# Attention, routed experts and a gated layer on one core: scatters in succession, rows turned by VectorE, masks in quarters

## The chip, the core and the metric

The kernel runs on one core of a Trainium2 chip. The metric is the device time of one execution in microseconds (us). TensorE (PE) multiplies matrices into PSUM; VectorE (DVE), ScalarE (ACT) and GpSimd (POOL) work on tiles; SyncE (SP) does nothing but issue DMAs here. ACT and POOL issue DMAs too. PEld is TensorE's loading of weights.

## What is computed

The reference, cut to what matters:

```python
# attention: q, k, v (4, 8, 576, 64), causal window of 64
s = where(mask, q @ k.T / 8, -1e9);  x = softmax(s) @ v        # 2304 rows of 512
# routed layer: 8 experts, two per row
z = x @ w_gate + log1p(exp(x @ w_noise)) * noise
w, e = softmax of the top 2 of z
y[row] = sum over the two e of  w * (relu(x @ w1[e]) @ w2[e])
# last layer, 512 -> 2048 -> 512
h = y @ w_in;  out = (h * clip(h + 3, 0, 6) / 6) @ w_out
```

All arrays are float32. Each large product is made of three passes (high by high, low by high, high by low), so weights and rows are split into a high and a low half first: POOL splits the weights (`split_hi`, `split_lo`), ScalarE and VectorE the rows.

## The kernel before

**Attention.** The 2304 rows are 18 tiles of 128. `iteration(T)` of each engine handles several tiles at different stages; on TensorE tiles 4 to 15 run in a hardware loop of three rounds of four. `scores` (L1613) first writes the mask into PSUM as a product with the identity: in the loop one 128x128 product of 512 columns for each half of the heads (L1627, masks prepared by POOL in `masks_in`), outside it four 64x64 quarters (L1634); then come 32 products of 64x128 (L1649). Then TensorE turns the scaled scores, multiplies with v, turns the result and computes the gate's logits.

**Routing.** VectorE routes rows in five lots of 3 or 4 tiles. When a lot's slots are known (L1293), POOL scatters its rows with two indirect DMAs per tile (L807) from `x_cur` to `x_sorted` in DRAM, one region per expert. `keep_x` (L825) copies a normalised tile to `x_cur`; VectorE's `normalise` may write tile T only when tile T - 4 is kept. Expert 0 starts on the rows of the first three lots. The third lot is the one that its start waits for: POOL's order there is

```python
first_there(c)
for n in range(2 * LOTS[FIRST_LOT][1]):
    scatter(LOTS[FIRST_LOT][0] + n // 2, n % 2)
    if n < PIECES: split_hi(0, c, PIECES, n, n + 1)
    else: split_lo(0, c, c + 1, PIECES, n - PIECES, n - PIECES + 1)
    if n % 4 == 3: keep_x(kept); kept += 1
keep_x(kept)
```

with c = 3, the fourth of eight chunks of expert 0's weights. After that ACT loads three blocks of `x_in` (L984), TensorE turns them (L1788), ScalarE and VectorE split them, and the first product (L1804) starts.

**Experts.** For each of eight experts, two parts (the second of 256 rows) of eight units: 12 products into the hidden layer (`hidden`, L1804), 12 out of it (`project`, L1822). ScalarE takes the relu of a unit as high half (L1035), VectorE the low half (L1350). Rows of the next expert are loaded by ACT in four quarters (`load_quads`, L993) and turned in 32x32 blocks by VectorE (L1338); results are turned by VectorE (L1373) and stored by ACT in four quarters (`store_y`, L1049). Expert 0 stores its first part at unit 1 of its second part. SP loads the weights into a ring of four stages, each when the splits have freed a stage. SP writes zeros to `y_sorted` in four DMAs (L589), two of them at the end of attention.

**Last layer.** Rows are taken in six groups of three tiles. POOL gathers each tile's two rows of y (L901, into `ya` and `yb`), VectorE mixes them (`mix`, L1384 and L1386, into `yb`), TensorE turns the mixed tile with four 128x128 transposes (`transpose_x2`, L1867), ScalarE and VectorE split it into `x2s` (L1056, L1393). This is done one group ahead; the first group's tiles are turned in the last expert's second part, at units 5, 6 and 7 (`LAST_AT`), those of later groups at units 5, 8 and 11 of the group before (`X2_AT`). A group has 16 units c: `hidden2` (12 products, L1922), VectorE's chain `g_chain` (L1531, L1533, ScalarE's L1154, L1537), and `project2` (9 products, L1938), which takes the chain's result of the unit before. SP loads w_in and w_out; the first four chunks of w_out go out as soon as the splits of w_in free the stages, within the last expert.

## Time and profile before

| what | value |
|---|---|
| median of 3 runs | 975.36 us (972.03 to 975.81) |
| the profiled execution | 974.75 us |
| its span | 972.2 us |
| mean granted TensorE clock | 0.991 |
| PE busy, share of the span | 97% |
| PEld, DVE, ACT, POOL busy | 90%, 45%, 24%, 45% |
| HBM read, written | 75.44 MB, 37.62 MB |

The span runs from the first to the last instruction of the trace. Times in rows are us from its start unless marked ns. A row of a timeline gives start, duration, engine, line, operation, tiles, count and, in brackets, the idle time in front and what ended it. PEclk 1.00 is 2.4 GHz, 0.50 is 1.2 GHz.

### The profile page before, as it was taken

The numbers are of one execution on the slowest core, as the hardware profiler recorded it, in microseconds if no ns is written. First come the engines' busy times: TensorE is split into PE (matmuls) and PEld (weight loads), VectorE is DVE, ScalarE is ACT, GpSimd is POOL, SyncE is SP. The second block draws the span as 40 slices with busy tenths as digits, with TensorE's granted clock in tenths as the row PEclk, the third lists the DMA queues.
The fourth block names the chain that finished last, engine by engine and source line by source line (L and its number), as shares of the span: only waits on it lengthen the run. The fifth ranks groups of instructions, "written<-read, shape, count | busy, mean of one in ns | idle before, by whom it ended". The sixth has DMA issues, their size and how long they took to land.

```text
span 972.2 us, 19158 instructions
## 1 busy us (share of the span) xinstructions
PE 944.6 (97%) x7544; PEld 879.2 (90%) x7544; DVE 440.5 (45%) x963; ACT 228.6 (24%) x549; POOL 433.2 (45%) x379
## 2 busy tenths in 40 slices
PE   6999879999999999999999999999999999999998
PEld 5777679999999999999999989889989989998997
DVE  3577755444333333232324465455455355354433
ACT  4767622111111111111111121211111111111111
POOL 4166686997777777776849255001001001000000
PEclk9999979999999999999999999999999999999999
DMA  9789967967484848484634451111101001000000
GB/s 180 163 185 249 282 213 245 269 155 217 109 215 110 216 110 217 110 219 96 182 80 123 115 174 44 37 35 31 51 22 43 33 22 43 33 1 1 33 1 32
DMA packets 151245, 114.13 MB, mean 117 GB/s; under 512 B 65776, under 2 KB 128272, under 8 KB 151168
## 3 DMA queue, kind: packets, MB, share of 16 engines
q1 hardware_dynamic: 103968, 74.28, 28.8%
q10 hardware_dynamic: 41376, 19.90, 9.4%
q0 software_dynamic: 5824, 18.91, 5.9%
q8 instruction: 50, 0.82, 0.4%
q14 instruction: 27, 0.22, 0.1%
HBM read 75.44 MB, written 37.62 MB: 116 GB/s over the span
## 4 chain that ended last, share of the span: by engine, by line
PE 87%; SPq 4%; DMA 3%; issue 2%; POOL 2%; DVE 1%; ACTq 1%; ACT 0%; DVEq 0%
PE PS L1822 21%; PE PS L1938 21%; PE PS L1804 20%; PE PS L1922 20%; SPq L566 2%; SPq L544 1%; PE PS L1686 1%; DMA k_later<-in_k_dram 1%; POOL x_sorted L807 1%; ACTq L1049 1%; PE PS L1867 1%; DMA y_sorted<-y_sb 1%; PE PS L1601 1%; PE PS L1665 1%; PE PS L1649 1%
## 5 line engine op out<-in xcount | busy, mean ns | idle before, releaser
L1822 PE MATMUL PS<-hs_room,W 128*128 128x256 f32 (+6 forms) x1536 | 227.2, 298 | 1.6 <-DVE hs_room L1350 1.6
L1804 PE MATMUL PS<-xs,W 128*128 128x256 f32 (+6 forms) x1536 | 227.8, 299 | 0.0
L1938 PE MATMUL PS<-W,gs 128*128 128x512 f32 x864 | 217.0, 395 | 1.4 <-DVE gs L1537 1.4
L1922 PE MATMUL PS<-x2s,W 128*128 128x384 f32 x1152 | 216.6, 337 | 0.0
L1822 PEld LDWEIGHTS PS<-hs_room,W 128*128 128x128 f32 x1536 | 214.1, 189 | 1.9 <-DVE hs_room L1350 1.8
L1804 PEld LDWEIGHTS PS<-xs,W 128*128 128x128 f32 x1536 | 215.0, 189 | 0.4 <-issue 0.4
L1922 PEld LDWEIGHTS PS<-x2s,W 128*128 128x128 f32 x1152 | 201.2, 188 | 7.2
L1938 PEld LDWEIGHTS PS<-W,gs 128*128 128x128 f32 x864 | 161.2, 188 | 32.3 <-issue 2.1
L1350 DVE SCALAR_TENSOR_TENSOR hs_room<-PS,hs_room 128x256 fp32r<-128x256 f32 (+6 forms) x128 | 59.5, 465 | 227.7 <-ACT hs_room L1035 227.7
L1035 ACT ACTIVATE hs_room<-PS 128x256 fp32r<-128x256 f32 (+6 forms) x128 | 53.2, 416 | 340.4 <-PE PS L1804 310.5
L768 POOL TENSOR_TENSOR W<-stage,ones_f 128x1024 fp32r<-128x1024 f32 (+1 forms) x56 | 85.9, 1540 | 85.2 <-PE PS L1822 78.6
L1154 ACT ACTIVATE gs<-PS 128x384 fp32r<-128x384 f32 x96 | 47.2, 492 | 306.6 <-DVE PS L1533 306.6
L901 POOL DMA_INDIRECT ya<-y_sorted,slot x18 | 17.2, 958 | 221.6 <-PE PS L1867 196.3
L1531 DVE TENSOR_SCALAR hc<-PS 128x384 f32<-128x384 f32 x96 | 53.5, 557 | 132.2 <-PE PS L1922 132.2
L785 POOL TENSOR_TENSOR W<-stage,W 128x1024 fp32r<-128x1024 f32 (+1 forms) x56 | 107.6, 1929 | 3.4
L1537 DVE SCALAR_TENSOR_TENSOR gs<-PS,gs 128x384 fp32r<-128x384 f32 x96 | 53.6, 558 | 60.1 <-ACT gs L1154 60.0
L779 POOL TENSOR_TENSOR W<-stage,W 128x512 fp32r<-128x512 f32 (+1 forms) x64 | 79.0, 1256 | 2.4
L762 POOL TENSOR_TENSOR W<-stage,ones_f 128x512 fp32r<-128x512 f32 (+1 forms) x64 | 65.8, 1049 | 0.0
L1533 DVE SCALAR_TENSOR_TENSOR PS<-hc,PS 128x384 f32<-128x384 f32 x96 | 53.9, 562 | 3.3
L807 POOL DMA_INDIRECT x_sorted<-x_cur,slot_cur x36 | 36.1, 1001 | 18.5 <-issue 14.1
L951 ACT ACTIVATE probs<-PS,negmax 128x128 f32<-128x128 f32 x144 | 39.4, 406 | 0.0
L1373 DVE STREAM_TRANSPOSE y_sb<-PS 128x256 f32<-128x256 f32 (+4 forms) x64 | 26.2, 466 | 19.1 <-PE PS L1822 19.0
(157 smaller groups left out, 613.3 us busy)
## 6 DMA issues: line engine op xcount, KB each, us to landing
stage<-in_moe_w_dram SPq DMA_DIRECT2D x36, 512.0 KB, 4.8
stage<-in_moe_w_dram SPq DMA_DIRECT2D x112, 128.0 KB, 3.2
x_sorted<-zeros SPq DMA_DIRECT2D x7, 1280.0 KB, 6.6
out_dram<-o_sb SPq DMA_DIRECT2D x18, 256.0 KB, 2.1
vD<-in_v_dram SPq DMA_DIRECT2D x68, 64.0 KB, 2.9
y_sorted<-y_sb ACTq DMA_DIRECT2D x32, 128.0 KB, 2.4
stage<-in_moe_w_in_dram SPq DMA_DIRECT2D x8, 512.0 KB, 4.9
stage<-in_moe_w_out_dram SPq DMA_DIRECT2D x8, 512.0 KB, 3.7
```

Source lines behind the costliest of these rows:

```text
L762: last = nc.gpsimd.tensor_tensor(w2_piece(chunk_at(parity, c, 0), i, pieces, True), w2_piece(stage[:, c % STAGES, :], i, pieces, False), o ...
L768: last = nc.gpsimd.tensor_tensor(chunk_at(parity, c, 0)[:, at], stage[:, c % STAGES, at], ones_f[:].broadcast_to([P, n]), ALU.mult)
L779: last = nc.gpsimd.tensor_tensor(w2_piece(chunk_at(parity, c, 1), i, pieces, True), w2_piece(stage[:, c % STAGES, :], i, pieces, False), w ...
L785: last = nc.gpsimd.tensor_tensor(chunk_at(parity, c, 1)[:, at], stage[:, c % STAGES, at], chunk_at(parity, c, 0)[:, at].bitcast(F32), ALU. ...
L1350: nc.vector.scalar_tensor_tensor(hs[:, c % 2, 1, 0:n], HP_[:, c % 2, 0:n], 0.0, hs[:, c % 2, 0, 0:n].bitcast(F32), ALU.max, ALU.subtract). ...
L1531: nc.vector.tensor_scalar(hc[:, c % 2], h, 3.0, 0.0, ALU.add, ALU.max).then_inc(hc_done, 1)
L1533: nc.vector.scalar_tensor_tensor(G6[:, c % 2], hc[:, c % 2], 6.0, h, ALU.min, ALU.mult).then_inc(g6_done, 1)
L1537: nc.vector.scalar_tensor_tensor(gs[:, c % 2, 1], G6[:, c % 2], 1.0 / 6.0, gs[:, c % 2, 0].bitcast(F32), ALU.mult, ALU.subtract).then_inc( ...
L1804: last = nc.tensor.matmul(HP_[:, c % 2, 0:n], W[:, par, 0, b, at:at + P], xs[part][:, a, kd, 0:n], start=start, stop=(kd == KD - 1 and (a, ...
L1822: last = nc.tensor.matmul(y_bank(part, m)[:, 0:n], W[:, par, 1, b, at:at + P], hs[:, c % 2, a, 0:n], start=(c == 0 and (a, b) == PASSES[0] ...
L1922: last = nc.tensor.matmul(H2P[:, c % 2, :], W[:, 0, kd // 2, b, at:at + P], x2s[par][:, a, kd, :], start=first, stop=(kd == KD - 1 and (a, ...
L1938: last = nc.tensor.matmul(OP[:, tt, :], gs[:, c % 2, a, tt * P:(tt + 1) * P], W[:, 1, c // FC, b, at:at + DM], start=(c == 0 and (a, b) == ...
```

## The change

- Masks: quarters in the loop too. Three of the eight quarters of a round differ between rounds; they lie in `masks_at`, written by POOL at first and by VectorE twice in the loop. The large `masks_in` goes.
- Third lot: the eight pieces of the split come first, then the eight scatters in succession, then three copies to `x_cur`.
- One of the three first loads of `x_in` is issued by SP, the others by ACT.
- Zeros of y: one DMA of 640 rows behind expert 1's first loads, in place of four DMAs of 1536 rows in all.
- Expert 0's first part is stored at unit 5 of the second part, not at 1.
- w_in is loaded in four quarters per chunk, its rows in the order that 32x32 turns give. w_out's first chunk waits for the last expert's first store.
- Mixed tiles 3 to 17: mixed at units 4, 7, 10; stored by SP to `x2_rows` in DRAM and loaded back in four quarters into `ya`; turned by VectorE at units 7, 10, 13 into `yb`; split at units 8, 11, 14 from there. Tiles 0 to 2 are still turned by TensorE, and their second mixing step is four instructions that write `ya` in the new order.
- Gathers wait for the split of the tile three before, not for its transposes.

```diff
-    X2_AT = (5, 8, 11)
+    MIX_IN = (4, 7, 10)
+    TURN_IN = (7, 10, 13)
+    X2_IN = (8, 11, 14)
...
+            wait_sent(sp, 0, FIRST_LOT)
+            for j in range(1, PARTS[0][1], 2):
+                sp.dma_start(x_in[0:block_rows(0, j), j], x_sorted[block_row(0, j):block_row(0, j) + block_rows(0, j), :])\
+                    .then_inc(x_loaded[j], 16)
...
             load_expert(1, 1, 0, QCH - BESIDE)
-            for n in range(len(ZERO_AT), ZERO_PARTS):
-                zero_y(n)
+            zero_y()
...
+                sp.wait_ge(w_ready, E * SCH + c - STAGES + 1)
+                for b in range(QUADS):
+                    sp.dma_start(stage_dst(c, False)[b * QW:(b + 1) * QW], w_in_q[b][c // 2][:, (c % 2) * CH:(c % 2 + 1) * CH])\
+                        .then_inc(stage_full[c % STAGES], 16)
...
+                if c == 0:
+                    sp.wait_ge(y_stored[0], 16 * QUADS * E)
                 load_chunk(E + 1, c, w_out[2 * c * P:2 * (c + 1) * P, :].rearrange("(n p) d -> p n d", p=P), c < QCH)
...
+            def x2_quads(T, tt):
+                sp.wait_ge(x2_ready, T + 1)
+                sp.dma_start(x2_rows[T * P:(T + 1) * P, :], yb[:, tt, :]).then_inc(x2_put[tt], 16)
+                sp.wait_ge(x2_put[tt], 16 * (T // GT))
+                for b in range(QUADS):
+                    sp.dma_start(ya[b * QW:(b + 1) * QW, tt].rearrange("p (a c) -> p a c", a=QUADS),
+                                 x2_rows[T * P:(T + 1) * P, b * P:(b + 1) * P].rearrange("(a w) c -> w a c", w=QW))\
+                        .then_inc(x2_got[tt], 16)
...
+            for gi in range(TILES // GT):
+                for tt in range(GT):
+                    if GT * (gi + 1) < TILES:
+                        x2_quads(GT * (gi + 1) + tt, tt)
+                for tt in range(GT):
+                    T = GT * gi + tt
+                    sp.wait_ge(o_moved, T + 1 + GT)
+                    sp.dma_start(out[T * P:(T + 1) * P, :], o_sb[:, tt, :]).then_inc(o_stored[tt], 16)
...
             first_there(c)
+            split_hi(0, c, PIECES)
+            split_lo(0, c, c + 1, PIECES)
             for n in range(2 * LOTS[FIRST_LOT][1]):
                 scatter(LOTS[FIRST_LOT][0] + n // 2, n % 2)
-                if n < PIECES:
-                    split_hi(0, c, PIECES, n, n + 1)
-                else:
-                    split_lo(0, c, c + 1, PIECES, n - PIECES, n - PIECES + 1)
-                if n % 4 == 3:
-                    keep_x(kept)
-                    kept += 1
-            keep_x(kept)
-            kept += 1
+            for _ in range(3):
+                keep_x(kept)
+                kept += 1
...
             def gather(T):
-                pool.wait_ge(t2_full, T + 1)
+                if T >= GT:
+                    pool.wait_ge(x2_split, T - GT + 2)
...
-                    if c == (1 if first else 0):
+                    if c == (5 if first else 0):
                         store_y(e, 0, base)
...
+                if gi == 0:
+                    for b in range(QUADS):
+                        of = slice(b * P, (b + 1) * P)
+                        last = nc.vector.scalar_tensor_tensor(
+                            ya[:, tt, :].rearrange("p (k b i) -> p b k i", b=QUADS, k=KD)[:, b],
+                            yb[:, tt, of].rearrange("p (k i) -> p k i", k=KD), gate[:, 1, bass.ds(Tn, 1)],
+                            part[:, of].rearrange("p (k i) -> p k i", k=KD), ALU.mult, ALU.add)
...
+            def turn_x2(gi, tt):
+                dve.wait_ge(x2_got[tt], 16 * QUADS * gi)
+                nc.vector.transpose(x2_view(tt).rearrange("p k (a i) -> p a k i", a=QUADS),
+                                    ya[:, tt].rearrange("p (a k w) -> p a k w", a=QUADS, k=KD)).then_inc(x2_turned, 1)
...
-                        if c in X2_AT and not (last and par == 1):
-                            tt = X2_AT.index(c)
-                            transpose_x2(GT * (gi + 1) + tt, tt)
```

In `scores` the loop's branch with one product per half goes; each quarter takes its mask from `masks`, or from `masks_at` where it differs between rounds.

## Rows read from the trace of the kernel before

**Rows 1.** The page: busy us of each engine, share of the span, instructions.

```profile
PE 944.6 (97%) x7544; PEld 879.2 (90%) x7544; DVE 440.5 (45%) x963; ACT 228.6 (24%) x549; POOL 433.2 (45%) x379
```

**Rows 2.** Timeline of PE, last layer: starts of three project2 (start, us, ...).

```profile
590.09 2.26 PE L1938 MATMUL PS<-W,gs 128*128 128x512 f32 x9
...
594.27 2.26 PE L1938 MATMUL PS<-W,gs 128*128 128x512 f32 x9
...
598.89 2.26 PE L1938 MATMUL PS<-W,gs 128*128 128x512 f32 x9
```

**Rows 3.** Groups of DVE by line and form: busy us, mean ns | idle before.

```profile
L1344 DVE TENSOR_TENSOR xs<-x_in,xs 128x512 fp32r<-128x512 f32 x29 | 26.8, 925 | 0.0
L1338 DVE STREAM_TRANSPOSE x_in<-x_in 128x512 f32<-128x512 f32 x30 | 21.1, 704 | 7.4 <-DMA x_in<-x_sorted 7.4
```

**Rows 4.** Timeline of DVE, last layer: two starts of a chain.

```profile
590.29 0.56 DVE L1531 TENSOR_SCALAR hc<-PS 128x384 f32<-128x384 f32 x1 [1.91 <-PE PS L1922]
...
594.47 0.56 DVE L1531 TENSOR_SCALAR hc<-PS 128x384 f32<-128x384 f32 x1 [0.47 <-PE PS L1922]
```

**Rows 5.** DMA issues: count, KB each, median us from issue to landing.

```profile
out_dram<-o_sb SPq DMA_DIRECT2D x18, 256.0 KB, 2.1
vD<-in_v_dram SPq DMA_DIRECT2D x68, 64.0 KB, 2.9
```

**Rows 6.** Timeline of all engines, attention: mask and scores in and after the loop.

```profile
97.17 0.60 PE L1627 MATMUL PS<-masks_in,ident_b 128*128 x2
...
97.70 1.10 PE L1649 MATMUL PS<-qkT 64*64 64x128 f32 x32
...
109.28 0.41 PE L1634 MATMUL PS<-masks,ident_b 64*64 64x512 bf16 x4
...
109.52 1.04 PE L1649 MATMUL PS<-qkT 64*64 64x128 f32 x32
```

**Rows 7.** Waits: engine, line, releaser, us in total, times, longest.

```profile
PE PS L1601 <- DMA k_later<-in_k_dram: 4.6, 4, 2.2
```

**Rows 8.** Chain that ended last, at the entry to the experts (start, us, what).

```profile
102.39 6.92 issue
...
122.92 2.75 DMA x_sorted<-x_cur,slot_cur
```

**Rows 9.** Timeline of PE: first transpose of x_in.

```profile
128.49 1.11 PE L1788 MATMUL PS<-ident,x_in 128*128 128x128 f32 x4 [3.61 <-DMA x_in<-x_sorted]
```

**Rows 10.** Timeline of POOL: four pieces of a low split; a later lot's scatter.

```profile
128.13 2.78 POOL L779 TENSOR_TENSOR W<-stage,W 128x256 fp32r<-128x256 f32 x4
...
138.65 0.98 POOL L807 DMA_INDIRECT x_sorted<-x_cur,slot_cur  x1 [0.31 <-issue]
```

**Rows 11.** Timeline of DVE: one step of routing, of two lots.

```profile
107.41 0.19 DVE L1290 TENSOR_TENSOR noisy<-hot,place 128x32 f32<-128x32 f32 x1
...
133.84 0.74 DVE L1290 TENSOR_TENSOR noisy<-hot,place 128x24 f32<-128x24 f32 x1
```

**Rows 12.** Three windows: length, busy us of PE, PEld, DVE, ACT, POOL; PEclk, DMA, GB/s.

```profile
124.00:125.00 1.00, 0.63 (x4) 0.42 (x4) 0.93 (x5) 0.00 (x0) 1.00 (x2) 1.00 0.55 213
128.80:138.20 9.40, 9.04 (x53) 7.39 (x51) 5.80 (x17) 2.77 (x5) 9.17 (x15) 0.50 0.53 147
548.00:552.00 4.00, 4.00 (x23) 4.00 (x22) 3.14 (x5) 0.59 (x1) 0.45 (x1) 0.57 0.46 137
```

**Rows 13.** Timeline, expert 0, second part: the store of the first part and PE.

```profile
173.72 5.29 ACTq L1049 DMA_DIRECT2D y_sorted<-y_sb  x4
...
180.00 1.69 PE L1822 MATMUL PS<-hs_room,W 128*128 128x256 f32 x12 [1.59 <-DVE hs_room L1350]
```

**Rows 14.** Timeline, last expert, second part: store, first gather, first transpose.

```profile
533.15 2.64 ACTq L1049 DMA_DIRECT2D y_sorted<-y_sb  x4
...
541.15 1.01 POOL L901 DMA_INDIRECT ya<-y_sorted,slot  x1 [7.37 <-DMA y_sorted<-y_sb]
...
547.66 0.83 PE L1867 MATMUL PS<-ident,yb 128*128 128x128 f32 x4 [2.04 <-DVE yb L1386]
```

More of the change, by code:

```diff
@@ L377, in attention_moe_ffn @@
         x2_ready = sem("x2_ready")
+        x2_put = [sem(f"x2_put{i}") for i in range(GT)]
+        x2_got = [sem(f"x2_got{i}") for i in range(GT)]
+        x2_turned = sem("x2_turned")
         t2_full = sem("t2_full")
@@ L458, in v_there, with mask_kind, masks_of @@
             return 64 * (T // RV + 1)
+        def mask_kind(t, s):
+            return 2 * s + (1 if half(t, s)[1] == 0 else 0)
+        VARIED = [(k, s) for k in range(LOOP_TILES) for s in range(2)
+                  if len({mask_kind(t, s) for t in range(LOOP[0] + 1 + k, LOOP[1] + 1, LOOP_TILES)}) > 1]
+        assert len(VARIED) == 3
+        def masks_of(i):
+            first = LOOP[0] + 1 + i * LOOP_TILES
+            return [(n, mask_kind(first + k, s)) for n, (k, s) in enumerate(VARIED)
+                    if i == 0 or mask_kind(first + k, s) != mask_kind(first + k - LOOP_TILES, s)]
+        LOOP_STEPS = (LOOP[1] - LOOP[0]) // LOOP_TILES
+        LAST_VARIED = max(k for k, _ in VARIED)
         def lot_of(t):
@@ L1168, in two_groups @@
                         g_hi(F2C * gi + c, c)
-                        if c in X2_AT and not (last and par == 1):
-                            tt = X2_AT.index(c)
+                        if c in X2_IN and not (last and par == 1):
+                            tt = X2_IN.index(c)
                             x2_hi(GT * (gi + 1) + tt, tt, 1 - par)
@@ L1314, in _ @@
                     move_lg(T - 3)
+                for i in range(1, LOOP_STEPS):
+                    if T + 1 == LOOP[0] + 1 + (i - 1) * LOOP_TILES + LAST_VARIED:
+                        for n, kind in masks_of(i):
+                            last = nc.vector.tensor_copy(masks_at[:, n], masks[:, kind])
+                        last.then_inc(mask_set, LOOP_TILES)
                 for n in due(T, 3):
@@ L1620, in scores @@
                     pe.wait_ge(s_mask, 2)
-                if T == LOOP[0] + 1:
-                    pe.wait_ge(m_all, 5)
+                if i is not None and T == LOOP[0] + 1:
+                    pe.wait_ge(mask_set, up(LOOP_TILES, i))
+                carried(i)
                 first = [half(T, s)[1] == 0 and i is None for s in range(2)]
                 for x in range(2):
-                    if i is not None:
-                        mask = masks_in[:, bass.ds(i, 1), T - 1 - LOOP[0]].rearrange("p o n -> p (o n)")
-                        nc.tensor.matmul(SC[:, T % 2, x, :].rearrange("p (h w) -> p h w", w=P),
-                                         ident_b[:], mask.unsqueeze(1).broadcast_to([P, HP, P]),
-                                         start=True, stop=False, skip_group_check=True)
-                        continue
                     part = slice(x * WIN, (x + 1) * WIN)
                     for s in range(2):
-                        mask = masks[part, 2 * s + (1 if first[s] else 0)]
+                        varied = (T - 1 - LOOP[0], s)
+                        if i is not None and varied in VARIED:
+                            mask = masks_at[part, VARIED.index(varied)]
+                        else:
+                            mask = masks[part, mask_kind(T, s)]
                         nc.tensor.matmul(SC[s * WIN:(s + 1) * WIN, T % 2, x, :].rearrange("p (h w) -> p h w", w=P),
@@ L1864, in transpose_x2 @@
                 pe.wait_ge(x2_split, T + 1)
-                bank = X2_FIRST if isinstance(T, int) and T < GT else XTP
                 for kd in range(KD):
-                    last = nc.tensor.transpose(bank[:, kd * P:(kd + 1) * P], yb[:, tt, kd * P:(kd + 1) * P], ident[:])
+                    last = nc.tensor.transpose(X2_FIRST[:, kd * P:(kd + 1) * P], ya[:, tt, kd * P:(kd + 1) * P], ident[:])
                 last.then_inc(t2_full, 1)
@@ L1951, in two_groups @@
                             project2(gi, c - 1)
-                        if c in X2_AT and not (last and par == 1):
-                            tt = X2_AT.index(c)
-                            transpose_x2(GT * (gi + 1) + tt, tt)
                     if not (last and par == 1):
```

84 lines of the change are left out of this document (39 added, 45 removed).

## The prediction

> **What bounds the kernel now.** I read the busy line of the page first: TensorE is busy for 944.6 of 972.2 us, every other engine for less than half [rows 1]. So only two kinds of edit can pay: TensorE work that is taken away, and TensorE waits that end sooner. Then the steady stretches in the timeline, for the price of one step; then the waits, the chain and the clock at the two places where TensorE stands still: the entry from attention to the experts (about 125 us) and the entry to the last layer (about 546 us).
>
> **Mixed rows turned by VectorE.** In the last layer a unit of work (12 products with w_in, 9 with w_out) has a period of 594.27 - 590.09 = 4.18 us; the unit with one tile's four TensorE transposes has 598.89 - 594.27 = 4.62 us [rows 2]. The difference, 0.44 us, lies on the path, for nothing else separates the units. The change takes it from tiles 3 to 17: 15 x 0.44 = **6.6 us**; tiles 0 to 2 keep theirs.
>
> What it adds must lie beside TensorE. On VectorE one 32x32 transpose of 128x512 from SBUF takes 0.70 us [rows 3], and the subtraction x2_lo now reads SBUF: 0.93 us in the row nearest to it [rows 3]. In a unit without a mix VectorE stood idle 1.91 us before its next chain, in one with a mix 0.47 us [rows 4]. A turn behind a mix (units 7 and 10) thus starts the next chain 0.70 - 0.47 = 0.23 us late. The chain is three steps and one of ScalarE, 590.29 to about 592.5, and its result is used at 594.27 [rows 2, 4], so 1.7 us are spare: cost 0. If that cover went, each turn would cost up to 0.7 us, 15 of them 10.5 us.
>
> The turn also waits for a round trip through DRAM: SP stores the mixed tile, waits, and loads it back in four pieces. The mix ends at about 594.0 (0.47 us before the next chain, [rows 4]); its turn comes three units, 12.5 us, later (11.0 where no other mix stands before it). The store is nearest to that of the output, 256 KB in 2.1 us, the loads to the 64 KB loads of v, 2.9 us [rows 5]; with about 0.6 us for each of four issues I estimate 2.1 + 2.4 + 2.9 = 7.4 us. VectorE then finds the data there. Queued behind SP's waits are only the output stores of the group that ends later. The gathers now wait for x2_lo three tiles back in place of the transposes; they run a group ahead. Cost 0.
>
> The Trainium skill speaks against this step: VectorE: DVE Perf Modes, Rules for kernel authors, says to turn a 128x128 on TensorE where PSUM will do as its destination. By that rule the term would be nothing; by the rows, 6.6 us. I go by the rows, as TensorE is the full engine.
>
> **Masks in quarters.** In the loop, mask to first score product takes 97.70 - 97.17 = 0.53 us; outside it the four quarters take 109.52 - 109.28 = 0.24 us [rows 6]. Twelve tiles would give 12 x 0.29 = 3.5 us if TensorE set the pace. It does not throughout: it waits 4.6 us for loads of q and k that SP issues in order [rows 7], and most of what is won before each is waited away there. Ends 0 and 3.5; I take 0.6, what two tiles win, as the looped tiles behind the last such wait are about two. The few small mask copies on VectorE and the shorter start of POOL cost 0.
>
> **Third lot's scatters.** POOL waits 6.92 us from 102.39 for the lot's slots, then scatters eight times with pieces of a weight split between; the last starts at 122.92, lands after 2.75 us, and x_in comes from it [rows 8]. TensorE idles 3.61 us for it, until 128.49 [rows 9]. After, the eight pieces go into the 6.92 us: at 2.78 us for four [rows 10], 5.6 us at most, so they fit. Scatters in succession come every 0.98 + 0.31 = 1.29 us [rows 10]: from 109.31 the last starts at 109.31 + 7 x 1.29 = 118.3, 4.6 us sooner. Against that, VectorE works out the slots while POOL now splits: such a step took 0.19 us alone and 0.74 us beside a split [rows 11]. With seven of them on the way the cost lies between 0 and 7 x 0.55 = 3.9 us; I take 1.0, as some two of seven met a split there. With the 0.6 of the masks the rows arrive 4.2 us sooner, at 124.3. TensorE's own work ended at 128.49 - 3.61 = 124.9, less 0.6: the same moment. **4.2 us**, between 0.7 and 6. The copies to x_cur that move behind the scatters are wanted only by the last normalisation, some 4 us later: cost 0. One of three x_in loads moves to SP, which is idle then, and the zeros of y leave the DMA engines during the scatters and come later, smaller; both 0, and the store that waits for the zeros comes later still.
>
> **The clock at that entry.** At 124 to 125 us, TensorE busy for 0.63, the granted clock is 1.00 (2.4 GHz); behind the idle stretch, from 128.8 to 138.2, it is 0.50 (1.2 GHz), with TensorE busy for 9.04 of these 9.4 us [rows 12]. Without the idle stretch the first units run at full speed. Nothing regained is one end; half of the 9.04 us, 4.5, the other. Attention's end stays sparse, so a shorter fall may remain: I take **2.0 us**.
>
> **Store of y of expert 0.** ScalarE's queue is held 5.29 us by four stores issued at 173.72, just behind four loads, and TensorE then waits 1.59 us for VectorE [rows 13]. Four units later the loads have landed. The store must land before the end of the part, three units on, and what is late then is VectorE's move of y, wanted two units later. Between 0 and 1.6; I take **1.5 us**.
>
> **Loads of w_out.** The last expert's first store is issued from 533.15, while two loads of w_out are under way; the first gather starts at 541.15, and TensorE waits 2.04 us for the mixed tile, until 547.66 [rows 14]; then the clock is 0.57 for 4 us [rows 12], which costs another 1.7. After, the store goes alone. If it lands 2.3 us sooner (5.4 us from first issue) the wait goes. But then four loads of 512 KB start at the same moment as the gathers, and the mix's second step comes in four pieces, some 0.4 us more. Ends 0 and 3.7; I take **1.5 us**. The w_in loads in quarters add 24 issues on SP, whose next work is paced by POOL's splits: 0.
>
> **Sum.** 6.6 + 4.2 + 2.0 + 1.5 + 1.5 = 15.8 us. The profiled execution took 974.75 us (span 972.2), 0.6 below the median of 975.36, so 974.75 - 15.8 = **959.0 us**.
>
> **Rivals.**
> - *The change does not do what it says at the last layer: the gathers meet the loads of w_out.* The stall at 546 us stays, since what the store loses in company the gathers gain. For: both are released by one semaphore, 2 MB against 1.5 MB. Against: the gathers are few and early. 974.75 - 14.3 = 960.5 us. Chance 0.28.
> - *Scatters in succession land no sooner.* They back up in POOL's queue, and the entry terms fall to the masks' 0.6. For: eight of 256 KB at 1.29 us ask for 200 GB/s. Against: later lots run so already [rows 10]. 974.75 - (6.6 + 0.6 + 1.5 + 1.5) = 964.6 us. Chance 0.14.
> - *The turn is no cheaper on VectorE.* Chains start late and TensorE waits as long as its transposes took; the 6.6 goes. 974.75 - 9.2 = 965.6 us. Chance 0.06. This is what the rule of the Trainium skill's VectorE page would make of it.
> - *Slower: the round trip is late.* Beyond 11.0 or 12.5 us, plus 1.7 spare, each turn holds VectorE's chain and then TensorE. At 15.5 us a group loses 1.3 + 1.3 + 2.8 = 5.4 us, five groups 27 us: 974.75 + 27 - 15.8 = 986 us. It decides from about 14.8 us on, where five groups lose 16 us; that is twice my estimate. For: SP handles three tiles in turn. Against: the DMA engines are nearly idle there. Chance 0.04.
>
> **How the numbers follow.** The forecast has 0.48. Its bounds add to 6.6 + 0.7 = 7.3 and to 6.6 + 6 + 4.5 + 1.6 + 3.7 = 22.4, so 967 to 952 us; ends at once are unlikely, and the rivals at 960.5, 964.6 and 965.6 lie inside. I give 953 to 966. A measurement can tell about 0.5%, 4.9 us, from no change: all cases but the late round trip pass that. Faster 0.91, within 0.05 (VectorE's two additions both on the path, together with a later entry), slower 0.04.
>
> **What would show it.** Right: units of 4.18 us throughout the last layer, and a turn without a DMA wait; last third-lot scatter at about 118, first x_in transpose at about 124, and a clock of 1.00 for most of 125 to 135; no wait of TensorE in expert 0; a wait under 1 us before the first mixed tile. Wrong: VectorE waiting for x2 loads, slots ready after 111 us, a clock that stays at 0.50 behind the entry, or units longer than 4.3 us.

## The result and the profile after

The change took the median from 974.12 us to 966.05 us (ten runs of each, 962.23 to 968.79 after), a ratio of 0.9912 with the 95% interval 0.9893 to 0.9931. Run once more beside other kernels it gave the same ratio, 0.9912 (0.9884 to 0.9940). So it is faster by some 8 us where 15.8 were forecast; the first median lies 0.05 us above the upper end of the forecast's range, the second, 964.60, inside it.

The profiled execution of the change, 968.79 us with a span of 967.0, was the longest of its ten; the second profile below, with a span of 962.1, is read beside it for that reason. The page's busy line, to be held against [rows 1]:

```profile
PE 936.2 (97%) x7508; PEld 875.4 (91%) x7508; DVE 452.0 (47%) x991; ACT 227.8 (24%) x549; POOL 429.4 (44%) x377
```

TensorE lost 8.4 us of work and VectorE took on 11.5. For where the waits went, the span is cut at five landmarks of TensorE's timeline. The second profile of the change is the one named "again" below.

| stage, us | before | change | change again | w_out later (e2) |
|---|---|---|---|---|
| start to the loop's first mask | 29.0 | 31.2 | 28.8 | 31.0 |
| to the masks of tile 16 (loop) | 74.6 | 72.5 | 73.4 | 70.8 |
| to the first product of expert 0 | 30.1 | 28.6 | 26.3 | 26.8 |
| to the last expert's second part | 397.7 | 397.7 | 398.0 | 393.3 |
| to the first product with w_in | 27.7 | 30.4 | 28.9 | 25.1 |
| to the end of the span | 413.1 | 406.6 | 406.7 | 406.7 |

The last line gains 6.5 us, as forecast. The loop and the entry behind it gain 3.5 us in the first profile and 4.9 in the second. The experts gain nothing, and the entry to the last layer, which was to gain 1.5, loses 2.7 and 1.2. Ahead of the loop the first profile already takes 2.2 us more than before, the second 0.2 less.

**Last layer.** Timeline of TensorE, two starts of project2 (start, us, ...), for [rows 2]:

```profile
590.99 2.26 PE L1996 MATMUL PS<-W,gs 128*128 128x512 f32 x9
...
595.17 2.26 PE L1996 MATMUL PS<-W,gs 128*128 128x512 f32 x9
```

From one project2 to the next 4.18 us pass here and in 91 of all 95 steps (78 before); two take 4.22, one 4.29 and one 2.62, these last two as before, and none of the fifteen of 4.62 is left. The groups of VectorE by line and form, from 570 to 960 us (busy us, mean ns | idle before), for [rows 3], then the DMA issues of the same stretch, for [rows 5], and VectorE's waits from 566 us on:

```profile
L1445 DVE STREAM_TRANSPOSE yb<-ya 128x512 f32<-128x512 f32 x15 | 10.6, 704 | 0.0
L1452 DVE TENSOR_TENSOR x2s<-yb,x2s 128x512 fp32r<-128x512 f32 x15 | 10.4, 692 | 0.0
```

```profile
x_rows<-yb SPq DMA_DIRECT2D x15, 256.0 KB, 2.0
ya<-x_rows SPq DMA_DIRECT2D x60, 64.0 KB, 2.0
```

```profile
DVE hc L1590 <- PE PS L1980: 130.3, 84, 1.9
DVE gs L1596 <- ACT gs L1193: 59.9, 95, 2.0
```

The turn takes 704 ns as forecast, with no idle time before it, and no wait of VectorE there is for a DMA: store and loads land in 2.0 us each. From the end of a mix to the landing of its last load 5.3 to 7.0 us pass (7.4 were estimated), inside the 11.0 to 12.5 us that they have. The subtraction x2_lo takes 692 ns, as it did before the change, and not 0.93.

**Entry to the experts.** The slots of the third lot, before and after, on VectorE:

```profile
108.38 0.17 DVE L1293 CAST slot_cur<-slot_f 128x8 int32<-128x8 f32 x1
```

```profile
109.53 0.17 DVE L1332 CAST slot_cur<-slot_f 128x8 int32<-128x8 f32 x1
```

Timelines of POOL and VectorE in the change, the same step of VectorE before it, TensorE in the change, then two steps of the chain that ended last, for [rows 8, 9]:

```profile
109.97 1.01 POOL L847 DMA_INDIRECT x_sorted<-x_cur,slot_cur  x1 [1.97 <-DVE slot_cur L1332]
...
118.93 0.97 POOL L847 DMA_INDIRECT x_sorted<-x_cur,slot_cur  x1 [0.30 <-issue]
```

```profile
121.80 2.14 DVE L1315 TENSOR_TENSOR hot<-iota_e,top_f 128x24 f32<-128x24 f32 x2
```

```profile
122.72 0.42 DVE L1276 TENSOR_TENSOR hot<-iota_e,top_f 128x24 f32<-128x24 f32 x2
```

```profile
124.96 0.63 PE L1757 MATMUL PS<-ident,x_new 128*128 128x128 f32 x4 [2.42 <-DVE logits L1270]
127.23 1.12 PE L1847 MATMUL PS<-ident,x_in 128*128 128x128 f32 x4 [1.64 <-DMA x_in<-x_sorted]
...
132.33 4.03 PE L1863 MATMUL PS<-xs,W 128*128 128x368 f32 x12
```

```profile
118.93 4.32 DMA x_sorted<-x_cur,slot_cur
123.36 3.83 DMA x_in<-x_sorted
```

The last scatter goes out at 118.93 instead of 122.92 and, in this profile, lands in 4.32 us instead of 2.75. TensorE's wait for the rows shrank from 3.61 to 1.64 us, but a wait of 2.42 us for VectorE stands ahead of it: two small steps of the last lot's choice take 2.14 us beside POOL's next split. The same two took 0.42 us before, and 0.78 to 1.30 us beside that split in e1, e2, e10 and the second profile, where TensorE waits 0.92 to 1.58 us there.

The longer landing does not belong to scatters in succession as such. In the second profile SP, whose load of rows waits for the last scatter, issues it 2.82 us after that scatter was issued; in e1, e6, e8 and e10 it does so after 2.8 us too, and in e7 and e9 the landing took 4.5 and 4.7 us by the chain. Why it comes in two sizes stays open. The second profile, POOL and SP:

```profile
118.33 0.97 POOL L847 DMA_INDIRECT x_sorted<-x_cur,slot_cur  x1 [0.30 <-issue]
121.15 0.35 SPq L684 DMA_DIRECT2D x_in<-x_sorted  x1
```

In the first profile the clock then fell to half, as before; in the second it did not. The window from 128 to 132 us of the change, and the same of the change again (length, busy us of PE, PEld, DVE, ACT, POOL; PEclk, DMA share, GB/s), for [rows 12]:

```profile
128.00:132.00 4.00, 3.64 (x28) 2.79 (x27) 2.19 (x5) 1.70 (x3) 3.92 (x7) 0.50 0.77 217
```

```profile
128.00:132.00 4.00, 3.96 (x29) 3.48 (x30) 3.61 (x13) 1.06 (x2) 3.92 (x7) 1.00 0.69 200
```

**Expert 0, second part.** SP, ScalarE's queue, VectorE and TensorE in the change, then the chain, for [rows 13]:

```profile
162.15 6.32 SPq L665 DMA_DIRECT2D stage<-in_moe_w_dram  x8
170.16 1.89 ACTq L1029 DMA_DIRECT2D x_in<-x_sorted  x4
180.48 0.71 DVE L1383 STREAM_TRANSPOSE x_in<-x_in 128x512 f32<-128x512 f32 x1 [5.30 <-DMA x_in<-x_sorted]
181.55 1.69 PE L1881 MATMUL PS<-hs_room,W 128*128 128x256 f32 x12 [1.60 <-DVE hs_room L1395]
```

```profile
171.56 8.90 DMA x_in<-x_sorted
```

The store no longer holds ScalarE there, and TensorE waits 1.60 us all the same (1.59 before): VectorE now waits 5.30 us for the rows of expert 1, which take 8.90 us to land beside the weights that SP issued from 162 us on.

**Entry to the last layer.** Loads of w_out, gathers, mix and first transpose, then the chain, for [rows 14]:

```profile
537.96 1.93 SPq L657 DMA_DIRECT2D stage<-in_moe_w_out_dram  x4
538.21 1.01 POOL L937 DMA_INDIRECT ya<-y_sorted,slot  x1 [5.73 <-DMA y_sorted<-y_sb]
539.52 0.96 POOL L937 DMA_INDIRECT yb<-y_sorted,slot  x1 [0.30 <-issue]
546.17 0.75 DVE L1429 TENSOR_SCALAR PS<-ya,gate 128x512 f32<-128x512 f32 x1 [3.81 <-DMA yb<-y_sorted,slot]
546.96 1.12 DVE L1434 SCALAR_TENSOR_TENSOR ya<-yb,gate,PS 128x128 f32<-128x128 f32 x4
548.14 1.11 PE L1925 MATMUL PS<-ident,ya 128*128 128x128 f32 x4 [3.83 <-DVE ya L1434]
```

```profile
539.52 6.62 DMA yb<-y_sorted,slot
```

The store alone landed sooner, 6.1 us after its first issue instead of 7.7, and POOL waited 5.73 us for it instead of 7.37. Then the four loads of w_out were issued 0.25 us before the first gather, the gather of yb took 6.62 us, and TensorE waited 3.83 us instead of 2.04. Behind the wait the clock was 0.50 from 548 to 552 us (0.57 before).

### The profile page after: what moved, and what is told of

The parts are those of the page before. It is cut to its first block, busy times and chain, and to the rows that moved or that the text cites. A ratio compares the mean times of both kernels' runs of the same rounds, so it can differ in the third digit from the quotient of the medians.

```text
span 967.0 us, 19179 instructions
## 1 busy us (share of the span) xinstructions
PE 936.2 (97%) x7508; PEld 875.4 (91%) x7508; DVE 452.0 (47%) x991; ACT 227.8 (24%) x549; POOL 429.4 (44%) x377
## 4 chain that ended last, share of the span: by engine, by line
PE 85%; DMA 5%; SPq 5%; DVE 2%; issue 1%; POOL 1%; ACTq 0%; ACT 0%; DVEq 0%; POOLq 0%
PE PS L1996 21%; PE PS L1881 21%; PE PS L1863 20%; PE PS L1980 20%; SPq L594 3%; SPq L572 2%; DMA x_in<-x_sorted 1%; DMA k_later<-in_k_dram 1%; PE PS L1745 1%; POOL x_sorted L847 1%; DMA yb<-y_sorted,slot 1%; DMA noise_sb<-in_moe_noise_dram 1%; DMA y_sorted<-y_sb 0%; DMA x_sorted<-x_cur,slot_cur 0%; PE PS L1661 0%
## 5 line engine op out<-in xcount | busy, mean ns | idle before, releaser
L1996 PEld LDWEIGHTS PS<-W,gs 128*128 128x128 f32 x864 | 161.3, 188 | 32.3 <-issue 2.1
L847 POOL DMA_INDIRECT x_sorted<-x_cur,slot_cur x36 | 35.8, 993 | 17.4 <-DVE slot_cur L1332 9.3
```

Of the source, the lines that this page charges most:

```text
L1996: last = nc.tensor.matmul(OP[:, tt, :], gs[:, c % 2, a, tt * P:(tt + 1) * P], W[:, 1, c // FC, b, at:at + DM], start=(c == 0 and (a, b) == ...
```

## The experiments

Each was timed beside the kernel before on one chip: e1 to e4 on one, e5 to e8 on a second, e9 to e12 on a third. Between these groups the ratio is to be compared, not the median. The waits are TensorE's: before the turn of the last x_new, before the first turn of x_in, and before the first mixed tile; "parts" are the lengths of expert 0's two parts.

| kernel | wait x_new | wait x_in | parts of expert 0 | wait mixed tile | median | ratio to before, interval |
|---|---|---|---|---|---|---|
| before | 0.75 | 3.61 | 36.2, 24.5 | 2.04 | 974.12 | |
| change | 2.42 | 1.64 | 36.2, 24.5 | 3.83 | 966.05 | 0.9912 (0.9893 to 0.9931) |
| e1 | 1.46 | none | 34.1, 24.1 | 2.12 | 964.28 | 0.9903 (0.9875 to 0.9932) |
| e2 | 1.58 | 0.49 | 34.1, 24.4 | 0.72 | 958.45 | 0.9848 (0.9820 to 0.9876) |
| e3 | 0.36 | 5.90 | 35.7, 24.6 | 3.63 | 969.38 | 0.9954 (0.9934 to 0.9974) |
| e4 | 0.36 | 5.32 | 35.3, 24.5 | 2.15 | 967.24 | 0.9925 (0.9897 to 0.9953) |
| e5 | 1.02 | 4.18 | 36.1, 24.7 | 1.50 | 972.79 | 1.0006 (0.9985 to 1.0027) |
| e6 | 1.61 | none | 34.1, 22.6 | 3.27 | 962.37 | 0.9908 (0.9884 to 0.9931) |
| e7 | 0.80 | 0.92 | 34.1, 24.2 | 2.98 | 964.58 | 0.9930 (0.9907 to 0.9953) |
| e8 | none | 0.55 | 34.1, 22.6 | none | 958.00 | 0.9858 (0.9832 to 0.9883) |
| e9 | 2.44 | 2.26 | 35.8, 23.8 | 3.67 | 966.93 | 0.9916 (0.9891 to 0.9942) |
| e10 | 0.92 | none | 34.1, 23.8 | 3.14 | 964.51 | 0.9903 (0.9882 to 0.9925) |
| e11 | 1.06 | none | 34.1, 26.5 | 3.21 | 964.60 | 0.9912 (0.9884 to 0.9940) |
| e12 | 0.37 | 2.87 | 34.1, 26.7 | 1.11 | 971.78 | 0.9972 (0.9952 to 0.9992) |

**e1, loads of w_out without their wait.**

```diff
-                if c == 0:
-                    sp.wait_ge(y_stored[0], 16 * QUADS * E)
```

> The change with w_out's first chunk loaded as before, without its wait for the last expert's first store; all else as changed. Theory A (the loads that this wait releases meet the gathers, and that is why TensorE waits 3.83 us for the first mixed tile and not 2.04): the first gathered tile lands within 4 us of its issue instead of 6.65, though the store lands later again, and TensorE waits about 2.0 to 2.6 us; the stretch from the last expert's second part to the first w_in product is 27.7 to 28.3 us, not 30.4; the time falls by some 2 us against the changed kernel. Theory B (the second mixing step in four pieces and the new layout make it late): the wait stays at 3.5 us or more and the time does not fall.

**e2, loads of w_out behind the first gathers.**

```diff
-                    sp.wait_ge(y_stored[0], 16 * QUADS * E)
+                    for tt in range(GT):
+                        sp.wait_ge(g_full[tt], 32)
```

> The change with w_out's first chunk waiting for the gathers of the first three tiles, so that neither the store nor the gathers have its loads beside them. Theory A (company of the w_out loads): each gather lands within 4 us, the mixed tile is ready before TensorE comes to it or at most 0.5 us after, the granted clock stays at 1.00 there, and the stretch from the last expert's second part to the first w_in product falls from 30.4 to about 26.5 us; the time falls by about 4 us against the changed kernel. Theory B (the mix itself, or gathers that are slow by themselves): the wait stays above 2 us. If the late loads are themselves missed, ScalarE's first split of w_out waits for its chunk and the first group starts later instead.

The first gather and the first transpose in e1, then in e2:

```profile
532.69 1.01 POOL L935 DMA_INDIRECT ya<-y_sorted,slot  x1 [7.19 <-DMA y_sorted<-y_sb]
...
539.45 0.66 PE L1923 MATMUL PS<-ident,ya 128*128 128x128 f32 x4 [2.12 <-DVE ya L1432]
```

```profile
530.05 1.01 POOL L938 DMA_INDIRECT ya<-y_sorted,slot  x1 [5.63 <-DMA y_sorted<-y_sb]
...
536.96 0.66 PE L1926 MATMUL PS<-ident,ya 128*128 128x128 f32 x4 [0.72 <-DVE ya L1435]
```

In e1 the store shares the DMA engines, as before, and POOL waits 7.19 us and TensorE 2.12, as before. In e2 both store and gathers run alone, the wait is 0.72 us, and the stretch to the first product with w_in takes 25.1 us where the change takes 30.4 and 28.9. So the wait that the change put in is worth its 1.5 us of store only if the loads stay away until the gathers have landed too; released with the gathers, they cost more than they had cost the store. The interval of e2 lies below that of the change: the gain is real, and e2 beats both kernels. By that stretch 3.8 to 5.3 us of its 7.6 come from here (some 4 had been expected); 1.7 us come from two expert parts that ran faster for a reason that stays open (last section). e8 has the same edit of w_out without those faster parts, and its interval lies below that of the change as well. e1 and the change can't be told apart by their times.

The other profiles say the same. The stretch from the last expert's second part to the first product with w_in took 26.0 to 27.7 us with the loads as before (before, e1, e4, e5, e12), 27.9 to 30.4 with the wait of the change (change, e3, e6, e7, e9, e10, e11), and 25.1 and 24.6 behind the gathers (e2, e8); the first gather of yb landed in 3.4 to 3.8 us, in 6.4 to 6.6, and in 3.6.

**e3, the change with the old order of scatters and splits.**

```diff
-            split_hi(0, c, PIECES)
-            split_lo(0, c, c + 1, PIECES)
             for n in range(2 * LOTS[FIRST_LOT][1]):
                 scatter(LOTS[FIRST_LOT][0] + n // 2, n % 2)
+                if n < PIECES:
+                    split_hi(0, c, PIECES, n, n + 1)
+                else:
+                    split_lo(0, c, c + 1, PIECES, n - PIECES, n - PIECES + 1)
...
```

> The change with the third lot's scatters interleaved with the split's pieces again, as before; all else as changed. Theory C (succession brings the last scatter's issue 4 us forward but it lands later after its issue, because the queue is full, and the three loads of x_in then land together): with the pieces between them the last scatter is issued at about 123 us and lands within 3 us, and the first turn of x_in comes at about 128, less than 1.5 us later than the 127.2 of the changed kernel; the time rises by 0 to 1.5 us, within what can be told. Theory D (succession gave all that was forecast and something else ate it): the first turn comes 3 us or more later, at 130 or after, and the time rises by 3 us or more.

It took 969.38 us, 3.3 more than the change, with intervals that don't overlap (that of the change again, up to 0.9940, just does). Last scatter and first turn of x_in:

```profile
122.72 0.99 POOL L847 DMA_INDIRECT x_sorted<-x_cur,slot_cur  x1 [0.17 <-issue]
```

```profile
129.89 1.12 PE L1851 MATMUL PS<-ident,x_in 128*128 128x128 f32 x4 [5.90 <-DMA x_in<-x_sorted]
```

The first turn comes 2.7 us later than in the change, near the 3 us of theory D and beyond the 1.5 of theory C. Over all profiles the stretch from the masks of tile 16 to the first product takes 30.1 to 31.8 us with the old order (before, e3, e4, e5, e12) and 26.3 to 29.7 with the new (nine kernels). So the succession is worth some 3 us at this entry, and the rival by which scatters in succession land no sooner falls.

**e4, the last layer's part alone on the kernel before**: round trip, turn by VectorE, mix in quarters for tiles 0 to 2, gathers behind x2_lo.

```diff
-                        if c in X2_AT and not (last and par == 1):
-                            tt = X2_AT.index(c)
-                            transpose_x2(GT * (gi + 1) + tt, tt)
...
+                            if c in TURN_IN:
+                                turn_x2(gi + 1, TURN_IN.index(c))
...
```

> The kernel before with one part of the change alone: mixed tiles 3 to 17 stored, loaded back and turned by VectorE, w_in in quarters, the first three tiles' mix in the new order. Theory E (fifteen times 0.44 us of TensorE's transposes leave the path and nothing takes their place): the stretch from the first w_in product to the end falls from 413.1 to 406.5 us, every unit takes 4.18 us, and the time falls by 6.0 to 6.6 us against the kernel before (0.993). Rival F (VectorE or the round trip gives some back): units with a turn are longer than 4.3 us, VectorE waits for the loads of the mixed tile, and less than 5 us are gained.

It took 967.24 us, 6.9 less than before, and its last stretch 406.6 us instead of 413.1. The whole of the term is here, and it is most of the 8.1 us that the change gained.

**e5, the masks alone on the kernel before.**

```diff
-                        mask = masks_in[:, bass.ds(i, 1), T - 1 - LOOP[0]].rearrange("p o n -> p (o n)")
...
+                        if i is not None and varied in VARIED:
+                            mask = masks_at[part, VARIED.index(varied)]
+                        else:
+                            mask = masks[part, mask_kind(T, s)]
...
```

> The kernel before, with the masks in quarters alone (their part of the change; scatters, FFN2, stores and loads as before). By the term of the prediction the masks are worth two times 0.3 us at the entry only, so about 973.5 us. By the reading of the trace after they pay in the looped part of stage 1 too, 0.3 us a tile: from the first looped tile's masks to those of tile 16 it took 74.6 and 75.2 us in the two kernels with the old masks and 70.8 to 73.1 us in the four with the new. Then this stretch takes 71 to 73 us here, and the run about 3 us less than before, 971 us. If the stretch takes 74 us or more, the gain there belongs to another part.

**e9, the change with the old masks** (the same edit, taken back).

> The change, with the masks as before (one product of 128x512 over both halves a tile in the loop, all masks written ahead). The masks alone made the loop of stage 1 some 3 us shorter and the run no shorter (ratio 1.0006). Theory F (what the masks save reaches the end only where the third lot's scatters go out in succession, since otherwise GpSimd's splits between them fill the time): the loop takes 74 to 75 us again, the first turn of x_in comes 2 to 3 us later than in the change, and the time is 2 to 3 us longer, 966 us by the scale of the last runs. Rival G (the masks are worth nothing with either order of scatters): the time of the change within 1 us.

The loop's first masks and those of tile 16 in e5, then in e9:

```profile
30.74 0.40 PE L1647 MATMUL PS<-masks,ident_b 64*64 64x512 bf16 x1
...
101.39 0.41 PE L1647 MATMUL PS<-masks,ident_b 64*64 64x512 bf16 x4
```

```profile
29.14 0.60 PE L1673 MATMUL PS<-masks_in,ident_b 128*128 x2
...
104.65 0.41 PE L1680 MATMUL PS<-masks,ident_b 64*64 64x512 bf16 x4
```

70.7 us with quarters, 75.5 us without. Over all profiles the loop takes 74.2 to 75.5 us with the old masks (four kernels) and 70.7 to 73.6 with the new (ten), by the means 74.9 and 72.5. Some of this is the start of the loop: the shortest loops are among those that begin late (70.7 us from 30.7 on in e5, 73.1 from 28.7 on in e7). Counted from the start of the span, the masks of tile 16 come at 104.1 us with the old masks and at 102.2 with the new, by the means. So they save about 2 us by the end of the loop, where 0.6 had been forecast.

Yet e5's time is that of before. Its masks of tile 16 come 2.2 us sooner than before, its first turn of x_in and its first product only 1.0 us: with the splits between the scatters the entry is POOL's, and about half of what is won is waited away (TensorE's wait for x_in is 4.18 us in e5 and 3.61 before). The 1.0 us that is left does not show in the time. In e9, with scatters in succession, the first turn of x_in comes at 129.24 us, 1.4 to 4.2 later than in the two profiles of the change and in e10, and its median is 2.3 us above that of the change on the same chip, as theory F had it; but the intervals overlap almost wholly, so what the masks are worth in the end is not shown.

**e6, expert 1's weights held until its first rows have landed.**

```diff
+                        if first:
+                            sp.wait_ge(xq_loaded[0], 64)
```

> The change, but SyncE holds the loads of expert 1's chunks in the pair loop until expert 1's first rows have landed. Theory A (the moved store of expert 0 freed ScalarE, and TensorE's 1.6 us wait stayed since the load of the rows takes 10 us beside 1 MB of weights): the rows land within 6 us of their issue, VectorE's 5.3 us wait for them goes, TensorE's 1.6 us wait in expert 0's second part goes, and the time falls by 1.5 us against the change, if the later weights are still in time. Rival B (the weights then come late): the wait moves to TensorE's first product of expert 1 or to the splits of its weights, and the time is that of the change or longer. Rival C (the rows are slow by themselves, 10 us whatever runs beside them): the landing and both waits stay.

**e10, expert 0's store back at its old unit.**

```diff
-                    if c == (5 if first else 0):
+                    if c == (1 if first else 0):
```

> The change, with expert 0's store back at unit 1 of its second part (it was moved to unit 5). By the forecast the move was worth 1.5 us. By the trace after it is worth nothing, since VectorE's wait for the rows of expert 1 ends at the same time: TensorE's wait in that part is 1.6 us with either place, the stretch from the first product of that part to the first of expert 1 is 24.1 to 24.6 us as in all kernels so far with these weights, and the time is that of the change within 0.5 us.

VectorE's wait for the rows in e6, and store and wait in e10:

```profile
172.83 0.71 DVE L1385 STREAM_TRANSPOSE x_in<-x_in 128x512 f32<-128x512 f32 x1 [1.44 <-DMA x_in<-x_sorted]
```

```profile
169.41 5.17 ACTq L1085 DMA_DIRECT2D y_sorted<-y_sb  x4
...
175.10 0.42 DVE L1395 SCALAR_TENSOR_TENSOR hs_room<-PS,hs_room 128x256 fp32r<-128x256 f32 x1 [5.10 <-ACT hs_room L1071]
...
175.58 1.63 PE L1881 MATMUL PS<-hs_room,W 128*128 128x256 f32 x12 [1.44 <-DVE hs_room L1395]
```

In e6 the rows, issued from 166.37 us on, are there at 172.8 (6.4 us, where 6 had been expected), TensorE's wait is gone and the part takes 22.6 us instead of 24.2 (e7). So theory A holds for the cause. Rival B holds for the gain: expert 1's two parts take 32.3 and 23.5 us instead of 32.0 and 22.6, and the time is that of the change. In e10 the store holds ScalarE again: VectorE waits 5.10 us for ScalarE's relu, and TensorE 1.44 us for both, before VectorE comes to the rows at all (its wait for them, 1.49 us, ends at 177.01). In the change the same wait is ended by the rows. So removing the store alone is worth nothing, since the rows end a wait of the same length; the store at unit 1 with the weights held was not run. The part takes 23.8 us in e10, below the 24.1 to 24.6 expected, by the faster products of the last section.

**e7, filling transposes in the change.**

```diff
             gate_sum(TILES - 3)
+            fill(14)
             transpose_x(TILES - 2)
+            fill(8)
             turn_x(0, 0, Y[:, 0, :])
```

> The change, with 22 transposes of the identity added on TensorE where it waits at the entry of the first expert (14 before the turn of the last x_new, 8 before the first turn of x_in; 0.16 us each at 2.4 GHz, 3.6 us in all, in waits that took 2.4 and 1.6 us). Their results are overwritten. Theory D (the forecast's gain of 2 us of the clock is real and was lost in the profiled run of the change because TensorE stood still for 4 us there): the granted clock stays at 1.00 from 124 to 137 us, the first twelve products take 2.3 us and not 4.0, and the median comes to that of the faster runs of the change, 962 to 963 us. Rival E (the clock falls for what happened earlier, whatever stands in the gap): clock and time as in the change, or some tenths longer by transposes that reach beyond the waits.

**e11, the change again.**

> The change itself once more, for a second profile beside the others on one chip. In the first profile the clock fell to half at the entry of the first expert, in five of five other kernels with scatters in succession it did not. Theory H (the two clusters of its times, 962.2 to 963.7 and 965.7 to 968.8 us, are executions with and without the half clock there): if this profile has the clock at 1.00 from 124 to 140 us, its span is 961 to 963 us and the stretch from the first turn of x_in to the first product of the second part is 37.7 us, not 41.3. If the clock holds and the span is still 966 us, the clusters come from elsewhere.

**e12, filling transposes in the kernel before** (the same edit, with 6 and 22).

> The kernel before, with filling transposes of the identity where TensorE waits at the entry (6 before the turn of the last x_new, 22 before the first turn of x_in, 0.16 us each in waits of 0.8 and 3.6 us). Their results are overwritten. All five profiles of kernels with the old order of scatters have the clock at half for the first products. Theory D (the clock falls since TensorE stands still there): it stays at 1.00, the first part of expert 0 takes 34.1 us and not 36.2, the three turns of x_in take 0.6 us each and not 1.1, and the time is some 3.7 us shorter than before without any part of the change. Rival E (the cause lies earlier): the clock is at half again, and the time is that of before.

First turn of x_in and first products in e11, then in e12 with the wait in the second part:

```profile
125.02 0.66 PE L1847 MATMUL PS<-ident,x_in 128*128 128x128 f32 x4
...
128.53 2.25 PE L1863 MATMUL PS<-xs,W 128*128 128x368 f32 x12
```

```profile
128.78 0.97 PE L1792 MATMUL PS<-ident,x_in 128*128 128x128 f32 x4 [2.87 <-DMA x_in<-x_sorted]
...
133.70 2.24 PE L1808 MATMUL PS<-xs,W 128*128 128x368 f32 x12
...
178.73 1.76 PE L1826 MATMUL PS<-hs_room,W 128*128 128x256 f32 x12 [2.25 <-DVE hs_room L1350]
```

The window from 178 to 182 us in e11, columns as above:

```profile
178.00:182.00 4.00, 4.00 (x30) 4.00 (x29) 1.48 (x3) 0.39 (x1) 3.92 (x4) 0.79 1.02 300
```

In the profiles the clock at the entry goes with TensorE's standing still. Where it waited 3.6 us and more before the first turn of x_in (before, e3, e4 and e5, four kernels and not the five that the expectation counts), and where it waited 4.1 and 4.7 us in two waits (the change and e9), the granted clock fell to 0.50 (1.2 GHz) and the first part of expert 0 took 35.3 to 36.2 us. With 0.5 to 2.1 us of waits (e1, e2, e6, e10 and e11, and e7 and e8 with the fill) it took 34.1 at 1.00 (2.4 GHz). Since five of these seven kept the clock without a fill, e7 does not show what the fill does; e12 does, in one profile. It has no part of the change, and its clock fell too, to 0.62 from 128 to 132 us, where the kernel before had 0.50 from 128.8 to 138.2 [rows 12], but it was at 1.00 for the first products, though not for the turns of x_in; the first part took 34.1 us. So theory D holds in the main: with the fill the fall was shorter, and what was forecast at 2.0 us for the clock is 2.1. e12 ran 0.28% faster than before, 2.4 us by the medians where 3.7 had been expected, with an interval that just excludes no change.

The length of one wait does not settle it. At the entry to the last layer the clock fell behind waits of 2.04 us (before) and 2.12 us (e1), and stayed at 1.00 behind 2.15 us (e4) and 3.27 us (e6).

Nor need the gain reach the end. In e11 and e12 TensorE's wait in the second part came to 2.14 and 2.25 us, where it is 1.3 to 1.8 in the others (none in e6 and e8), the clock fell to 0.79 and 0.77 over the four us behind it, and the part took 26.5 and 26.7 us instead of 24.5: what the entry had won was given back there. In e7, which kept both, the median is 964.58 us, not 962 to 963, and its ratio is not below that of the change. Theory H came out in its two numbers, a span of 962.1 us and 37.6 us from the first turn to the second part's first product (41.3 in the first profile), but not as a cause of the clusters: of the 5.0 us between the two spans 1.5 had passed by the end of the loop, 2.3 lie in the entry ahead of the first product and 1.5 in the entry to the last layer, while the stretch from the first product to the second part of the last expert gained nothing (398.0 to 397.7 us). Where the clusters come from stays open.

**e8, the additions of e2, e6 and e7 together.**

> The change with three additions together: the loads of w_out held until the first three tiles are gathered, expert 1's weights held until its first rows have landed, and the 22 filling transposes at the entry. If each of the theories holds (7.6 us from w_out measured by the run before with a clock already at 1.00 in its profile, 1.5 us from the weights, up to 2 us from the clock), it takes 955 to 957 us and beats both kernels; if only the loads of w_out count, 958.5 us.

It took 958.00 us, ratio 0.9858; e2's 0.9848 lies inside its interval. Its first mixed tile finds TensorE busy:

```profile
539.42 0.66 PE L1932 MATMUL PS<-ident,ya 128*128 128x128 f32 x4
```

As the second half of its expectation said, only the loads of w_out count; the other two additions add nothing that the times show. e2, one wait moved, is the version to keep.

## Why the prediction was right, and where its sum failed

The direction and the mechanism of the largest term were right; the sum was 6 to 8 us too high (medians of 9.6 and 8.1 us gained), and the medians stand at the upper edge of the range. There the rivals at 964.6 and 965.6 stand as well, but by mechanisms that the runs refute: the scatters landed sooner, and the turn was cheaper on VectorE. Of the signs named for being right, the units of 4.18 us and the turn without a wait came in both profiles; the last scatter at 118, a first turn of x_in near 124 (125.0) and the clock of 1.00 came together in the second alone; the waits in expert 0 and before the first mixed tile stayed in both.

- *Mixed rows turned by VectorE, 6.6 us forecast*: 6.5 us by the last stretch, 6.9 by e4. Units of 4.18 us, turns without a DMA wait, round trip in time: cost, wait and overlap were right. The rule of the Trainium skill's VectorE: DVE Perf Modes, Rules for kernel authors, by which the turn belongs on TensorE, would have left this term at nothing; the trace disagrees here, since TensorE is the full engine and VectorE had the 0.70 us to spare.
- *Third lot's scatters, 4.2 us with the masks' share*: by the profiles 3.5 and 4.9 us for loop and entry together, 3.3 us by e3 for the succession alone. The order was right, the steps inside were less so. Slots were ready at 109.7 us, 1.15 later than before (forecast 1.0, right); the last scatter went out at 118.9 and 118.3 (118.7 with the terms for slots and masks). In the first profile it landed in 4.3 us and the rows in 3.8, where 2.75 and 2.67 were the times before; in the second the scatter took at most 2.8. TensorE's own work, forecast to end at the same moment, was held 2.42 and 1.06 us by VectorE beside POOL's next split, a meeting that the sum had costed only for the slots. The upper end of 6 us for this term follows from none of its numbers: 4.6 and the masks' 0.6 give 5.2.
- *Masks, 0.6 us*: mis-sized inside the loop, where they save about 2 us. The step "most of what is won before each wait is waited away there" failed for the loop; but at the entry half was waited away in e5, and alone the masks gave nothing that the time shows.
- *Clock, 2.0 us*: right in size where it held (2.1), nothing in the first profile of the change, and given back at the next wait in the second.
- *Store of y of expert 0, 1.5 us*: nothing. The step that failed is "four units later the loads have landed": they take 8.9 us. The prediction saw the store between the loads and TensorE's wait, and did not ask what VectorE would wait for next.
- *Loads of w_out, 1.5 us*: a loss of 1.2 to 2.7 us. This was the likeliest rival, that the gathers meet the loads. It priced the meeting at nothing gained; the trace showed the store 1.6 us sooner where 2.3 had been forecast, the gather of yb at 6.6 us, some 3 us longer than without the loads, and a clock of 0.50 behind the longer wait. The mix's second step took 1.12 us instead of 0.75, the 0.4 us that had been forecast. The argument "the gathers are few and early" weighed their number, when what counts is that the first of them stand on the path and start with 2 MB beside them.

Store and w_out together are 4.2 to 5.7 us of the miss, the clock another 2 in the first profile.

## What to carry to other kernels

Where one engine is full, work moved off it paid its share of the unit, and a round trip through DRAM of 5.3 to 7.0 us was free, since three units of 4.18 us lay between; this one term was forecast within 0.1 us of the last stretch from two rows. A wait that is removed in front of a full engine is worth only the distance to the next release: list every release that ends near it (here store and rows in expert 0, scatters and splits at the entry) before giving it a price. And a bulk load that is held back to let one transfer pass should be held until the last transfer on the path has landed, not until the first has.

## What the runs showed that was not expected

- The first indirect gather of yb, 256 KB, took 6.4 to 6.6 us beside four loads of 512 KB (seven kernels), 3.4 to 3.8 without them (seven kernels).
- The last of eight scatters in succession landed in 4.3 to 4.7 us in three profiles and within 2.8 to 3.1 us in six, with one and the same order of scatters.
- Two small steps of VectorE (128x24) took 2.14 us beside a split on POOL, where the same two took 0.42 us before the change.
- Twelve products of 256 columns come every 1.41 us in most of the experts' second parts, but every 1.36 us in some: in those of experts 3 and 4 in e1 and e2, which took 21.8 us instead of 22.6, and behind a wait of TensorE in expert 0's in e1, e9 and e10 and in expert 2's in e2. TensorE was busy throughout and the clock at 1.00 in either. Why stays open; no run was made on it.
- The span to the loop's first mask varies between 28.7 and 31.2 us from profile to profile, as much as most terms of this change are worth; the loop that follows makes part of it good.
